# Order of the first loads, of the first projection's waits, of tile 2's small operations and of the second MLP's transposes

## The edit

The loads of the first weights wait for tile 0's x instead of the logits. GpSimd's subtraction of the second group's maxima waits for `prob`. The first projection of tile 0 waits for its operands pass by pass; the semaphore of the first swaps is split in two. ScalarE's splits of weights 4 to 7 and of the second `wo1` part stand one step later. Tile 1's `prob` is copied later. Four small operations of tile 2 move from step 9 to step 10 of tile 0. In the second MLP the even double steps use banks 2 and 3 of `up` and the odd ones 0 and 1; the transposes of an output stand between the two groups of a `down2`, with their wait ahead of the last passes of its first group; ScalarE's copy is split in two, and VectorE's stands behind the first `frac`. In the last tile, high and low parts of the last two double steps are made by halves.

```diff
-    q = turning_step(t) + 1 if f is None else f + (f > turning_step(t))
+    q = turning_step(t) + 1 if f is None else f + (f > turning_step(t) and not (isinstance(t, int) and t == TILES - 1))
...
             load_x_start(0)
-            sp.wait_ge(logits_in[0], 16)
+            sp.wait_ge(x_in[0], 48)
             load_w1(0)
...
+                sp.wait_ge(turned_top, t * 2 + 3)
                 sp.wait_ge(y2_ready, t + 2)
                 sp.dma_start(out_v[t], ysum[:, :, 0:D]).then_inc(y_stored, 16)
...
             pool.wait_ge(max_done, 2)
+            pool.wait_ge(prob_copied, 1)
             nc.gpsimd.tensor_tensor(tapw[:, a:b, :], tapw[:, a:b, :],
...
-            for r in range(RING - 2):
-                split_hidden(TILES * F2 // RING - 1, r)
+            pool.wait_ge(last_hi, 2)
+            nc.gpsimd.tensor_tensor(gl[:, 1, :], hid[:, 1, :], gh[:, 1, :], ALU.subtract).then_inc(lo2, 1)
...
-                nc.scalar.activation(ysum.rearrange("p j (q d) -> p j q d", d=DB)[:, :, 0:4:3, :],
-                                     up[:, 0, :].rearrange("p (j q d) -> p j q d", j=TJ, q=2),
-                                     ACT.Copy).then_inc(turned_top, 1)
+                turned_bank = up[:, 2, :].rearrange("p (j q d) -> p j q d", j=TJ, q=2)
+                nc.scalar.activation(ysum[:, :, D:], turned_bank[:, :, 1, :], ACT.Copy).then_inc(turned_top, 1)
+                nc.scalar.activation(ysum[:, :, 0:DB], turned_bank[:, :, 0, :], ACT.Copy).then_inc(turned_top, 1)
...
+            def banks_of(r):
+                return two(up, r + 1)
...
+            def segment2_last(t):
+                j = t * TWOS + TWOS - 1
+                for r in range(AHEAD + 2, TWOS - 1):
+                    step2(t, r)
+                last_hi_of(j - 1, TWOS - 2)
+                turns_of(j, TWOS - 1)
+                cos_of(j, TWOS - 1)
+                last_hi_of(j, TWOS - 1)
+                output2_copy(t)
+                output2_top(t)
...
-            step1(0, 0, 0, extra=lambda: (split_w1_hi(4), split_w1_hi(5)))
-            step1(0, 0, 1, extra=lambda: (split_w1_hi(6), split_w1_hi(7)))
-            step1(0, 0, 2, extra=lambda: split_wo1_hi(1))
+            step1(0, 0, 0)
+            step1(0, 0, 1, extra=lambda: (split_w1_hi(4), split_w1_hi(5)))
+            step1(0, 0, 2, extra=lambda: (split_w1_hi(6), split_w1_hi(7)))
...
-            segment1(0, 0, extra={4: lambda: split_w1_hi(8), 5: lambda: split_w1_hi(9),
+            segment1(0, 0, extra={3: lambda: split_wo1_hi(1), 4: lambda: split_w1_hi(8), 5: lambda: split_w1_hi(9),
...
-                    if next_one:
-                        nc.vector.tensor_tensor(prob_next, rows, normal, ALU.mult)
-                    ins = nc.vector.tensor_tensor(prob[:, :, :], rows, normal, ALU.mult)
+                    ins = nc.vector.tensor_tensor(prob_next if next_one else prob[:, :, :], rows, normal, ALU.mult)
...
                 elif o == 7 and next_one:
+                    nc.vector.tensor_copy(prob[:, :, :], prob_next)
...
             mix_two_ahead = {9: (0, 1, 2, 3), 10: (4,), 11: (5, 6)}
+            mix_two_ahead_first = {10: (0, 1, 2, 3, 4), 11: (5, 6)}
...
                 frac_of(j, r, 0)
+                if behind_first:
+                    behind_first()
                 frac_of(j, r, 1)
...
-                    step2(t + 1, 3, ahead_of_prod=lambda: output2_bottom(t))
+                step2(t + 1, 3, behind_first=lambda: output2_bottom(t))
...
+            def segment2_last(t):
+                for r in range(AHEAD + 2, TWOS - 1):
+                    step2(t, r)
+                last_lo_of(F2 - 4)
+                step2(t, TWOS - 1)
+                last_lo_of(F2 - 2)
+                last_lo_of(F2 - 1)
+                output2_sum(t)
+                output2_bottom(t)
...
+            FIRST_WAITS = {0: ((tx_hi, 4),), 2: ((tx_split, 4),), 4: ((first_swap_hi, 1),), 5: ((first_swap_hi, 3),),
+                           7: ((first_swap_lo, 2),), 8: ((first_swap_lo, 3),)}
...
+                if ahead_of_last_a:
+                    ahead_of_last_a()
                 down_half(top, 0, a_hi, l, False, stop)
                 last_a = down_half(bottom, 1, a_hi, l, False, stop)
                 if stop:
                     last_a.then_inc(down_a_done, 1)
+                if between:
+                    between()
                 if start:
                     pe.wait_ge(acc_free, tile * 4 + 4)
                 down_half(top, 2, b_both, h, start, False)
                 down_half(bottom, 3, b_both, h, start, False)
-                if ahead_of_last:
-                    ahead_of_last()
...
-                if f == turning_step(t) + 1:
+                if f == turning_step(t) + 1 and not last:
                     pe.wait_ge(prod_done, k)
...
                 if r == AHEAD + 2:
+                    pe.wait_ge(turned_top, t * 2 + 1)
                     pe.wait_ge(y2_ready, t + 1)
...
-                b = r % 2 * 2
+                b = (r + 1) % 2 * 2
...
-                    down2(t + 1, 2, ahead_of_last=lambda: wait_turn_back(t, (t + 1) * TWOS + (AHEAD + 1), 4))
-                    turn_back(0)
-                    turn_back(1)
+                    down2(t + 1, 2, ahead_of_last_a=lambda: wait_turn_back(t, (t + 1) * TWOS + (AHEAD + 1), 4),
+                          between=turn_back_both)
```

More of the change, by code:

```diff
@@ L189, in mix_and_mlps @@
         tx_split = sem("tx_split")
-        first_swap = sem("first_swap")
+        first_swap_hi, first_swap_lo = sem("first_swap_hi"), sem("first_swap_lo")
         swap_in = [sem("swap_even_in"), sem("swap_odd_in")]
@@ L498, in turns_of @@
                 for h in range(2):
-                    nc.scalar.activation(turns[:, h, :], two(up, r)[:, h, :], ACT.Copy,
+                    nc.scalar.activation(turns[:, h, :], banks_of(r)[:, h, :], ACT.Copy,
                                          bias=QUARTER).then_inc(turns_done, 1)
@@ L530, in last_hi_of, with segment2 @@
                     nc.scalar.activation(two(gh, r)[:, h, :], two(hid, r)[:, h, :], ACT.Copy).then_inc(last_hi, 1)
-            def segment2(t, last=False):
+            def segment2(t):
                 for r in range(AHEAD + 2, TWOS):
                     step2(t, r)
[L535 to L543, removed]
+                step2(t + 1, 0)
+                step2(t + 1, 1, ahead_of_cos=lambda: output2_copy(t))
+                step2(t + 1, 2)
+                step2(t + 1, 3, behind_turns=lambda: output2_top(t))
+            def segment2_last(t):
[8 more added lines that the diff above has]
+                output2_top(t)
             act.wait_ge(consts, 1)
@@ L560, in _ @@
             act.wait_ge(tx_hi, 4)
-            nc.scalar.activation(xS[DB:, 0, 2, :], xT[0:DB, 0, 2, :], ACT.Copy).then_inc(first_swap, 1)
-            nc.scalar.activation(xS[DB:, 0, 0, :], xT[0:DB, 0, 0, :], ACT.Copy).then_inc(first_swap, 1)
-            nc.scalar.activation(xS[0:DB, 0, 0, :], xT[DB:, 0, 0, :], ACT.Copy).then_inc(first_swap, 1)
-            step1(0, 0, 0, extra=lambda: (split_w1_hi(4), split_w1_hi(5)))
-            step1(0, 0, 1, extra=lambda: (split_w1_hi(6), split_w1_hi(7)))
-            step1(0, 0, 2, extra=lambda: split_wo1_hi(1))
+            nc.scalar.activation(xS[DB:, 0, 2, :], xT[0:DB, 0, 2, :], ACT.Copy).then_inc(first_swap_hi, 1)
+            nc.scalar.activation(xS[DB:, 0, 0, :], xT[0:DB, 0, 0, :], ACT.Copy).then_inc(first_swap_hi, 1)
+            nc.scalar.activation(xS[0:DB, 0, 0, :], xT[DB:, 0, 0, :], ACT.Copy).then_inc(first_swap_hi, 1)
+            step1(0, 0, 0)
+            step1(0, 0, 1, extra=lambda: (split_w1_hi(4), split_w1_hi(5)))
+            step1(0, 0, 2, extra=lambda: (split_w1_hi(6), split_w1_hi(7)))
             def exp_among_steps(group):
@@ L593, in _ @@
                 segment2(t)
-            segment2(TILES - 1, last=True)
+            segment2_last(TILES - 1)
         @block.vector
@@ L687, in output2_bottom @@
             def output2_bottom(t):
-                turned_bank = up[:, 1, :].rearrange("p (j q d) -> p j q d", j=TJ, q=2)
+                turned_bank = up[:, 3, :].rearrange("p (j q d) -> p j q d", j=TJ, q=2)
                 dve.wait_ge(y_stored, t * 16 + 16 * (TILES + 1))
@@ L693, in output2_bottom @@
                 nc.vector.tensor_copy(ysum[:, :, DB:P], turned_bank[:, :, 0, :])
-                dve.wait_ge(turned_top, t + 1)
+                dve.wait_ge(turned_top, t * 2 + 2)
                 nc.vector.tensor_tensor(ysum[:, :, P:D], turned_bank[:, :, 1, :], ysum[:, :, D:],
@@ L723, in step1 @@
                 if two_ahead:
-                    for o in mix_two_ahead.get(f, ()):
+                    for o in (mix_two_ahead_first if first else mix_two_ahead).get(f, ()):
                         mix_op(t + 2, u, o)
@@ L746, in two, with banks_of @@
                 return ring[:, r % 2 * 2:r % 2 * 2 + 2, :]
+            def banks_of(r):
+                return two(up, r + 1)
             def frac_of(j, r, h):
```

(54 more changed lines are left out.)

## What the kernel has to compute

```python
def _attn_ref(x, weight_gen):          # x (2, 4096, 192), weight_gen (2, 4096, 8, 7)
    w = weight_gen - np.max(weight_gen, axis=-1, keepdims=True)
    w = np.exp(w)
    w = w / (np.sum(w, axis=-1, keepdims=True) + 1e-09)
    ...                                 # 6 rows of zeros ahead of each sequence
    out = np.einsum('bshk,bskhg->bshg', w, x_unf)   # 7 taps, 8 heads of 24
def _moe_ref(x, w_gate, w_val, w_out):  # (8192, 192), 192 x 1536, 1536 x 192
    gate = 1.0 / (1.0 + np.exp(-(x @ w_gate)))
    return (gate * (x @ w_val)) @ w_out
def _moe2_ref(x, w_in, w_out):          # 192 x 2048, 2048 x 192
    h = x @ w_in
    return (h * np.cos(h)) @ w_out
```

## The kernel as it stood

| what | value |
|---|---|
| median of three runs | 1223.73 us (1223.52 to 1224.79) |
| the profiled execution's own time | 1224.79 us |
| its span, first to last instruction | 1222.6 us |
| mean granted TensorE clock | 0.997 |
| busy: PE / DVE / ACT / POOL | 1195.7 / 906.4 / 742.8 / 368.2 us |
| PE busy in 0 to 30 us | 14.93 us |
| PE busy in 30 to 60 us | 28.87 us |
| PE busy in 1200 to 1222.6 us | 15.94 us |

### Its profile

How to read it: one execution, slowest core, us unless ns; L and a number is a source line. 1 busy time by engine, 2 the same in 40 slices (tenths; PEclk the granted TensorE clock), 3 DMA queues, 4 the chain that set the end, 5 groups by cost and what they waited for, 6 DMA issues and landing times.

```text
span 1222.6 us, 28307 instructions
## 1 busy us (share of the span) xinstructions
PE 1195.7 (98%) x10792; PEld 1076.0 (88%) x10792; DVE 906.4 (74%) x1395; ACT 742.8 (61%) x1263; POOL 368.2 (30%) x298
## 2 busy tenths in 40 slices
PE   5999999999999999999999999999999999999997
PEld 4979898988888888899988899999999999999986
DVE  8988898888888888888657666666666666666665
ACT  4544545444454445444568777777777777777775
POOL 5300000000000000000035555555555555555554
PEclk9999999999999999999999999999999999999999
DMA  9224220212202222121502221220122122112200
GB/s 222 62 75 111 85 85 33 77 58 84 83 26 84 58 84 67 42 67 43 156 28 78 66 65 51 64 64 29 48 64 64 51 64 64 38 40 64 65 1 26
DMA packets 29158, 80.62 MB, mean 66 GB/s; under 512 B 2500, under 2 KB 17474, under 8 KB 28992
## 3 DMA queue, kind: packets, MB, share of 16 engines
q1 hardware_dynamic: 29120, 80.08, 22.9%
HBM read 49.40 MB, written 18.87 MB: 56 GB/s over the span
## 4 chain that ended last, share of the span: by engine, by line
PE 50%; issue 26%; POOL 20%; DVE 2%; DMA 1%; POOLq 1%; ACT 0%; SPq 0%; DVEq 0%; ACTq 0%
PE up L895 32%; POOL gl L380 20%; PE acc L899 17%; DMA xs<-in_x_dram 1%; PE up L961 1%; DMA xS<-xT 0%; POOLq L382 0%; DVE acc L831 0%; POOL w1l L349 0%; POOLq L379 0%; DVE tap_b L827 0%; DVE tap_a L827 0%; ACT hid L463 0%; DVE xT L657 0%; DVE tsum L620 0%
## 5 line engine op out<-in xcount | busy, mean ns | idle before, releaser
L380 POOL TENSOR_TENSOR gl<-hid,gh 128x512 fp32r<-128x512 f32 x254 | 323.6, 1297 | 240.6 <-ACT gh L506 240.6
L751 DVE SCALAR_TENSOR_TENSOR tapw<-up,tapw 128x512 f32<-128x512 f32 x256 | 164.8, 685 | 105.6 <-ACT tapw L499 105.5
L895 PE MATMUL up<-xS,w1h 64*128 64x512 f32 x1152 | 239.3, 388 | 0.0
L759 DVE TENSOR_TENSOR hid<-tapw,up 128x512 f32<-128x512 f32 x256 | 164.4, 684 | 86.1 <-ACT tapw L513 85.8
L499 ACT ACTIVATE tapw<-up 128x512 int32<-128x512 f32 x256 | 139.3, 596 | 135.4 <-PE up L895 135.3
L463 ACT ACTIVATE hid<-up 128x512 f32<-128x512 f32 x192 | 115.0, 599 | 173.8 <-PE up L895 173.8
L476 ACT ACTIVATE gh<-hid 128x512 fp32r<-128x512 f32 x192 | 121.5, 633 | 136.4 <-DVE hid L711 136.0
L895 PE MATMUL up<-xT,w1h 64*128 64x512 f32 x1152 | 199.2, 388 | 3.1 <-DVE xT L657 2.8
L899 PE MATMUL acc<-gh,wo 64*128 64x512 f32 x1152 | 199.6, 389 | 0.0
L711 DVE TENSOR_TENSOR hid<-hid,up 128x512 f32<-128x512 f32 x192 | 131.3, 684 | 69.3 <-ACT hid L463 68.3
L373 POOL TENSOR_TENSOR w2l<-raw,w2h 128x384 fp32r<-128x384 f32 x8 | 8.1, 1017 | 567.4 <-ACT w2h L403 567.4
(11 more groups left out here) (104 smaller groups left out, 2042.5 us busy)
## 6 DMA issues: line engine op xcount, KB each, us to landing
xs<-in_x_dram SPq DMA_DIRECT2D x14, 960.0 KB
first_mlp_out<-outs SPq DMA_DIRECT2D x16, 768.0 KB, 3.3
xT<-first_mlp_out SPq DMA_DIRECT2D x16, 768.0 KB, 4.9
xS<-first_mlp_out SPq DMA_DIRECT2D x32, 384.0 KB, 7.0
xS<-xT SPq DMA_DIRECT2D x30, 384.0 KB, 4.9
out_dram<-outs SPq DMA_DIRECT2D x16, 384.0 KB, 2.6
raw<-in_moe_w_in_dram SPq DMA_DIRECT2D x16, 96.0 KB, 3.5
xs<-in_moe_w_out_dram SPq DMA_DIRECT2D x1, 1536.0 KB, 9.5
```

Of the source, the lines that this page charges most:

```text
L380: nc.gpsimd.tensor_tensor(gl[:, r, :], hid[:, r, :], gh[:, r, :], ALU.subtract).then_inc(lo2, 1)
L751: nc.vector.scalar_tensor_tensor(fracs[:, r % 2, h, :], two(up, r)[:, h, :], QUARTER, turns[:, h, :], op0=ALU.add, op1=ALU.subtract).then_ ...
L759: nc.vector.tensor_tensor(two(hid, r)[:, h, :], fracs[:, r % 2, h, :], two(up, r)[:, h, :], ALU.mult).then_inc(prod2_done, 1)
L895: return nc.tensor.matmul(up[:, bank, :], w[low][rows, k, cols], x_part[rows, u, part, :], start=n == 0, stop=n == PASSES - 1)
```

## Timing with the edit

Change in run time: -0.92%.

The kernel takes 1212.9 us (median of five runs, 1212.8 to 1214.11) against 1223.73 us before: a ratio of 0.9908, with a 95% interval of 0.9897 to 0.9918. The span of the profiled execution fell from 1222.6 to 1211.3 us. It is faster, as forecast, by 10.8 us where 6.6 were forecast; 1212.9 us lies under the range of 1213.8 to 1220.4.

A forecast was written before the change was run, and what follows sets the result against it. TensorE, busy 1195.7 of 1222.6 us, was taken to set the time; second MLP 1.8, end 1.6, tile 1 2.0 and start 1.2 us sum to 6.6 us, giving 1217.1 us, between 1213.8 and 1220.4.

The forecast's parts named there:

- the thirteen waits on the last copy of a turned output: Second MLP: TensorE's waits on that copy, 2.6 us in all; earlier transposes and split, earlier copies were to win 1.8 us.
- the transposes one pass earlier: Second MLP: the transposes of a turned output were said to come one pass earlier, part of the 1.8 us term.
- The prediction's fear of this place: Second MLP: earlier wait and split copies hold the low parts by 0.3 us in each of 15 tiles, 4.5 us.
- End: Last tile: the 1.2 us wait for GpSimd's low part goes; with the small wait behind and shorter last copy, 1.6 us.
- Tile 1: Waits on xT (1.1 of 2.8 us) and swapped halves (1.2 us) freed by moving tile 2's small operations; counted 2.0 us.
- Start: First projection of tile 0: pass-by-pass waits and a shorter scalar add, against later weights, were to win 1.2 us in all.
- The waits pass by pass: Start: the first projection, stopped half way until the last swap, was to end some 0.9 us sooner.
- The weights: Start: asked for only when x has landed, to come about 1 us later; ScalarE's splits and table load hold transposed copies.
- the smaller collision on VectorE: Start: the 1.54 us scalar add, beside a GpSimd pass that moves behind it, was to shrink by over 1 us.

## Looking back

### Why the prediction was right about the direction and wrong about the size

**The main cause is the stall of TensorE at each turned output of the second MLP: about 7 of the 11.3 us by which the span fell.** The next projection waited there for the last copy of the output. With the transposes and the copies of a turned output put back as before, and all else changed, the kernel took 1221.04 us instead of 1212.9, and its span was 7.2 us longer. The rest is the end (1.5 us), the start with tile 1 (2.1) and the way into the second MLP (0.6). These are read from the traces before and after; no run undid the end, tile 1 or the way into the second MLP alone.

**The step that failed: the worth of that wait was read from the list of waits.** The prediction took the thirteen waits on the last copy of a turned output as "2.6 us in all", and of these 1.8 us as winnable. The whole second MLP became 7.1 us shorter. The list counts idle time between the modelled end of a matmul and the next start, 0.20 us a time. But a matmul is shown as 0.39 us long while passes follow at 0.23, so a stall begins to cost before the engine counts as idle; and the next pass comes 0.31 us behind the first. By the starts, the pass ahead of the projection began at 872.51, the projection at 873.13 and its second pass at 873.44 us: 0.93 us where 0.45 are usual, so 0.48 lost. Thirteen such stalls are 6.2 us; the last two, which the list leaves out, lost 0.29 us (passes at 1156.78, 1157.19 and 1157.52) and 0.28. The distance from one turn to the next says the same: it fell from 35.54 to 35.04 us. With the transposes alone put back, each turn lost 0.24 us and the listed idle time was zero, yet the span was 4.5 us longer. The Trainium skill, in "Perfetto Trace Analysis", section "Tensor Engine Instruction (MATMUL, LD_WEIGHTS)", says that the end of a matmul in the profile is an estimate and not observed; no run here shows when a matmul truly ended, but matmuls shown as 0.39 us long start 0.23 us apart.

**A second reading was off in the same term.** The prediction had the transposes one pass earlier. It is two: they moved from behind the second group of a down projection to ahead of it, and seven passes instead of five now stand between them and the next projection, 1.70 us (865.77 to 867.47) instead of 1.24. The copies with the signal to TensorE took 1.63 us before (871.50 to 873.13). By these numbers they would just have fitted into 1.70, had VectorE been free; with the copies alone put back the kernel took 1217.8 us, because VectorE's copy then stood behind an operation of the sines' rounding that ended at 867.91, and the room was not enough. The prediction's fear of this place, that ScalarE's order and GpSimd's low parts would take back some of the gain, did not come true: in the trace after, TensorE waits for neither in the second MLP.

**End: right.** Forecast 1.6 us, measured 1.51. The last chunks' low parts, made by halves on two engines, come before TensorE asks; the wait of 1.2 us is gone.

**Tile 1: right for one of its two waits, wrong for the other.** The prediction counted 2.0 us from the waits on xT and on the swapped halves. Moving tile 2's four small operations behind tile 1's split (the low parts of its transposed x, made on VectorE) gave 1.0 us: the lead grew from 1.09 us at tile 1's transposes to 2.09 at tile 0's last projection, which waits for that split, and the listed wait of 1.13 us on xT is gone (from the pass ahead to this projection it is 0.52 us instead of 1.54). The wait on the swapped halves stayed at 1.2 us. It cannot fall by an earlier split, since the end of the split releases both TensorE and the transfer that swaps the halves: issued at 58.78 us before and 56.70 after, it was waited for until 64.36 and 62.28, 5.58 us both times.

**Start: right in size, 1.2 us forecast and 1.09 us of lead left at tile 1's transposes, but not for the reasons given; that the sizes agree is in part luck.** The first `down1`, the projection back, was 2.17 us earlier, and 1.1 us of that were lost again where TensorE waited (0.8 us in the list) for a product that VectorE, busy with tile 1's mix, had ready only at 39.5 us. The waits pass by pass, counted as 0.9 us, gave 0.6 to 0.8 us at the first `down1` against runs in which x came at the same time; with the old waits alone put back the span was 0.2 us longer and the time, 1214.49 us, could not be told from 1212.9. The weights came 2.23 us later, not 1, and held ScalarE's copies as foreseen; with the weights asked for early again, the first `down1` began at 30.60 us, no earlier than in the runs with the weights late and x at nearly the same time (30.56 to 30.74). In the trace of before that the prediction rests on, TensorE also ran at half clock (passes of 0.43 us, granted clock 0.55 to 0.60) from 24.27 to 28 us; in a second trace of the same kernel it did not, and the first `down1` was still at 33.04 us, where x had come 1.3 us later. How much of the start's gain is the order of the loads and how much the smaller collision on VectorE (the scalar add went from 1.54 to 0.18 us) was not separated.

**The way into the second MLP was not counted.** In tile 15 the step behind the one in which the other tiles transpose waited for the product just ahead of it: its projection began 0.66 us behind the last pass, at 634.20 us. With the banks alternating through that tile this wait is gone, and the lead grew by 0.57 us there, of 0.64 on the whole way.

### What to carry to other kernels

On an engine that works in a pipeline, read the cost of a stall from the starts on either side of it, against the usual distance between starts; here the list of idle time showed 0.20 us for a loss of 0.48, and none at all for one of 0.24, and a stall that recurs in each of 15 tiles makes that 7 us. Where the work repeats, the distance from one tile to the next (35.54 us against 35.04) gives the whole loss. When a buffer is handed back through a chain of copies, count how many passes lie between its filling and its next use: two more passes and a shorter chain took the stall away only together, since with either of them alone the kernel's span was 4.3 to 4.5 us longer than with both. A wait whose releaser also starts the transfer behind it doesn't shrink when that releaser comes earlier.

### What the runs showed of the hardware that was not expected

Two executions of the same kernel before differed in their first 30 us more than in their whole (x 1.3 us apart, the spans 0.4): in one the granted clock was 0.60 and 0.55 in the two stretches from 24 to 28 us, with passes of 0.43 us, the lower of the two levels (1.2 GHz of 2.4), after TensorE had stood still from 21.3 to 23.0 us, while in the other it stayed at 1.00 although TensorE stood still for 1.8 us there too. With the first weights asked for behind the logits, the first product with x began at 9.57 and 10.88 us in two executions of the kernel before and at 8.74 us in one of the kernel after; with the weights behind x, it began between 8.82 and 9.10 us in all five traces.
